# Zero products in small TensorE tiles, ahead of the first gram of a delta-rule recurrence kernel

## The diff under test

Two buffers are set to zero by VectorE at the start of its stream. TensorE waits for them and then issues products of zeros into PSUM banks 0 to 4 before its wait for the constants: 352 float32 products of 32 or 64 rows and 32 to 64 columns, 32 to 64 elements wide, which go round two, four or sixteen places of the array; then 16 products of 64 rows, 8 of 128 rows and again 12 of both kinds, 512 wide, in fp32r (float32 in one record); then 12 of 128 rows, 64 wide. Nothing reads what they write, and the first real product of each bank comes behind them in TensorE's order. The rest of the kernel is as before.

```diff
--- before.py
+++ after.py
@@ -160,6 +160,8 @@
         s_rows = sb("s_rows", [E3, 2, SLOTS, E3])
         y_rows = sb("y_rows", [128, 2, 2 * E3])
         y_t = sb("y_t", [E3, 2, SLOTS, PT])
+        warm = sb("warm", [128, 128])
+        warm_r = sb("warm_r", [128, 512], F32R)
 
         bank = [ctx.enter_context(nc.psum_tensor(f"bank{n}", [128, 512], F32)) for n in range(8)]
         p_b, p_ds, p_tr, p_ga, p_gr, p_y = bank[0:3], bank[3], bank[4], bank[5], bank[6], bank[7]
@@ -169,6 +171,7 @@
         ld_v = [sem(f"ld_v{x}") for x in range(3)]
         ld_kb, ld_r, ld_rm, st_y = ([sem(f"{n}{x}") for x in range(2)] for n in ("ld_kb", "ld_r", "ld_rm", "st_y"))
         consts = sem("consts")
+        warm_set = sem("warm_set")
         prod_done = sem("prod_done")
         ends_done = sem("ends_done")
         scale_done = sem("scale_done")
@@ -535,6 +538,35 @@
                               start=k == 0 and h == 0, stop=True, skip_group_check=True)
                 last.then_inc(y_done, 1)
 
+            def tiles(count, rows, cols, width, order):
+                for i in range(count):
+                    r, c, b = order[i % len(order)]
+                    mm(bank[b][c:c + cols, 0:width], warm[r:r + rows, 0:cols], warm[r:r + rows, 0:width],
+                       start=True, stop=True, skip_group_check=True)
+
+            pe.wait_ge(warm_set, 2)
+            tiles(128, 32, 32, 40, ((0, 0, 0), (32, 32, 0), (64, 64, 0), (96, 96, 0)))
+            tiles(32, 32, 32, 40, ((0, 0, 0), (64, 64, 0)))
+            tiles(32, 64, 64, 32, ((0, 0, 0), (0, 64, 0), (64, 0, 1), (64, 64, 1)))
+            tiles(32, 64, 64, 64, ((0, 0, 0), (0, 64, 0), (64, 0, 1), (64, 64, 1)))
+            tiles(32, 64, 40, 40, ((0, 0, 0), (0, 64, 0), (64, 0, 1), (64, 64, 1)))
+            tiles(32, 64, 32, 40, ((0, 0, 0), (64, 64, 0), (0, 32, 0), (64, 96, 0)))
+            tiles(32, 32, 64, 40, ((0, 0, 0), (32, 0, 1), (64, 64, 0), (96, 64, 1)))
+            tiles(32, 32, 32, 32, tuple((32 * i, 32 * ((i + j) % 4), j) for j in range(4) for i in range(4)))
+            for i in range(16):
+                at = 64 * (i % 2)
+                mm(bank[2 + i % 2][:, :], warm_r[at:at + 64, 0:128], warm_r[at:at + 64, :],
+                   start=True, stop=True, skip_group_check=True)
+            for i in range(8):
+                mm(bank[2 + i % 2][:, :], warm_r[:, 0:128], warm_r[:, :], start=True, stop=True, skip_group_check=True)
+            for i in range(4):
+                for at in (0, 64):
+                    mm(bank[2 + at // 64][:, :], warm_r[at:at + 64, 0:128], warm_r[at:at + 64, :],
+                       start=True, stop=True, skip_group_check=True)
+                mm(bank[4][:, :], warm_r[:, 0:128], warm_r[:, :], start=True, stop=True, skip_group_check=True)
+            for i in range(12):
+                mm(bank[2][:, 0:64], warm_r[:, 0:128], warm_r[:, 0:64], start=True, stop=True, skip_group_check=True)
+
             pe.wait_ge(consts, N_CONSTS)
             for t in TURNS:
                 for name, k, x in steps(t):
@@ -566,6 +598,8 @@
         @block.vector
         def _(dve):
             copy = nc.vector.tensor_copy
+            nc.vector.memset(warm[:, :], 0.0).then_inc(warm_set, 1)
+            nc.vector.memset(warm_r[:, :].bitcast(F32), 0.0).then_inc(warm_set, 1)
 
             def scan(k, half):
                 if half == 0:
```

## What the kernel has to compute

```python
def _attn_ref(r, k, v, w, a, b):           # 4 x 8 heads, 768 steps, head size 40
    state = np.zeros((B, H, D, D), dtype=np.float32)
    for t in range(S):
        y[:, :, t] = np.einsum('bhd,bhde->bhe', rt, state)
        Sa = np.einsum('bhde,bhe->bhd', state, at)
        state_decay = state * wt[:, :, None, :] - np.einsum('bhd,bhe->bhde', Sa, bt)
        state = state_decay + np.einsum('bhd,bhe->bhde', vt, kt)

def _moe_ref(x, w_gate, w_val, w_out):     # 3072 tokens, 320 -> 1536 -> 320
    gate = 1.0 / (1.0 + np.exp(-(x @ w_gate)))
    return (gate * (x @ w_val) @ w_out).astype(np.float32)

def _moe2_ref(x, w1, w2, w3, w_out):       # 320 -> 768 -> 320
    h = np.maximum(np.maximum(x @ w1, x @ w2), x @ w3)
    return (h @ w_out).astype(np.float32)
```

## Baseline

| | us |
|---|---|
| median of 3 runs | 1186.9 |
| lowest and highest run | 1175.24, 1191.12 |
| profiled execution, its own time | 1180.27 |
| its span | 1178.6 |
| TensorE busy (matmul) | 1059.9 (90%) |
| VectorE, ScalarE, GpSimd busy | 538.6, 386.1, 218.5 |
| mean granted TensorE clock | 0.93 |

### Profiler output for the unedited kernel

How to read it: one execution, slowest core, us unless ns; L and a number is a source line. 1 busy time by engine, 2 the same in 40 slices (tenths; PEclk the granted TensorE clock), 3 DMA queues, 4 the chain that set the end, 5 groups by cost and what they waited for, 6 DMA issues and landing times. The chain is left out here.

```text
span 1178.6 us, 21599 instructions
## 1 busy us (share of the span) xinstructions
PE 1059.9 (90%) x8784; PEld 883.1 (75%) x8784; DVE 538.6 (46%) x947; ACT 386.1 (33%) x809; POOL 218.5 (19%) x383
## 2 busy tenths in 40 slices
PE   3355989899999999879999999999997999999998
PEld 2245767778777777758888888888885888888887
DVE  4646767666765544356232323223324533433432
ACT  3434535455544433244222222222223311211221
POOL 1292926548082450000000000000000000000000
PEclk9555989999988999889999999999999999999999
DMA  5461344435432232463000110000000300000000
GB/s 139 105 145 39 91 107 107 109 85 130 115 76 61 55 77 66 113 186 92 1 28 1 42 38 1 1 0 0 0 0 6 99 23 1 23 23 1 22 23 22
DMA packets 53112, 66.22 MB, mean 56 GB/s; under 512 B 19929, under 2 KB 40665, under 8 KB 53025
## 3 DMA queue, kind: packets, MB, share of 16 engines
q1 hardware_dynamic: 53025, 65.00, 21.6%
HBM read 57.12 MB, written 7.86 MB: 55 GB/s over the span
## 5 line engine op out<-in xcount | busy, mean ns | idle before, releaser
L1119 DVE TENSOR_TENSOR hid<-gate,gbank 128x512 f32<-128x512 f32 x72 | 49.5, 687 | 203.6 <-ACT gate L1065 203.6
L360 POOL TENSOR_TENSOR inv_step<-lab,inv 128x30 f32<-128x30 f32 (+9 forms) x180 | 103.2, 573 | 198.5 <-ACT inv L713 184.8
L502 PE MATMUL bank<-a_m,lent_w 120*128 120x192 f32 (+1 forms) x288 | 78.0, 406 | 61.9 <-DVE lent_w L607 27.2
L850 PE MATMUL mbank<-x_hi,w_hi 128*128 128x512 f32 x324 | 127.5, 393 | 6.7 <-DVE w_lo L1304 6.7
L850 PE MATMUL mbank<-x_hi,w_lo 128*128 128x512 f32 x324 | 126.8, 391 | 0.0
L1065 ACT ACTIVATE gate<-gbank 128x512 f32<-128x512 f32 x72 | 43.1, 598 | 225.9 <-PE gbank L850 225.9
L368 POOL TENSOR_TENSOR inv<-inv,inv_step 128x30 f32<-128x30 f32 (+9 forms) x180 | 111.2, 618 | 14.1
L502 PEld LDWEIGHTS bank<-a_m,lent_w 120*128 120x128 f32 (+1 forms) x288 | 56.7, 242 | 72.7 <-issue 43.9
L1321 DVE TENSOR_TENSOR hid<-hid,mbank 128x512 f32<-128x512 f32 x72 | 49.5, 687 | 96.9 <-PE mbank L850 93.8
L850 PE MATMUL gbank<-x_hi,g_hi 128*128 128x512 f32 x216 | 84.9, 393 | 8.0 <-DVE v_lo L1099 8.0
L850 PE MATMUL mbank<-x_lo,w_hi 128*128 128x512 f32 x216 | 85.2, 394 | 0.0
(11 more groups left out here) (129 smaller groups left out, 2016.0 us busy)
## 6 DMA issues: line engine op xcount, KB each, us to landing
lent_x<-w_in SPq DMA_DIRECT2D x12, 742.5 KB, 5.9
lent_w<-kb_in SPq DMA_DIRECT2D x12, 720.0 KB, 6.5
r_m<-rm_in SPq DMA_DIRECT2D x24, 360.0 KB, 3.7
a_t<-a_in SPq DMA_DIRECT2D x12, 360.0 KB, 3.9
r_t<-r_in SPq DMA_DIRECT2D x11, 360.0 KB, 6.3
vu_rows<-v_in SPq DMA_DIRECT2D x24, 160.0 KB, 5.6
out<-o_sb SPq DMA_DIRECT2D x6, 640.0 KB, 3.2
x<-y_t SPq DMA_DIRECT2D x48, 60.0 KB, 2.6
```

The lines of the kernel that those rows point to most:

```text
L360: product = nc.gpsimd.tensor_tensor(part, column, row, op=ALU.mult)
L502: last = mm(p_ga[:, pos * cols:pos * cols + cols], kb_t[0:hd, k % 2, slot_of(g, par, pos), :], a_m[0:hd, n % 2, 2 * par + pos, 0:cols], st ...
L850: last = mm(out, w, x, start=n == 0, stop=n == len(seq) - 1)
L1119: nc.vector.tensor_tensor(hid[:, m % 2, :], gate[:, m % 2, :], p_val[m % 2][:, :], op=ALU.mult).then_inc(hid_done, 1)
```

## Measured

The edit cost 1.3% of the run time.

| | before | after |
|---|---|---|
| median of 10 runs | 1186.84 us | 1195.33 us |
| lowest and highest run | 1171.72, 1195.65 | 1191.27, 1216.87 |
| profiled execution, its own time | 1180.27 | 1204.54 |
| its span | 1178.6 | 1202.8 |

The ratio after to before is 1.0132, with a 95% interval of 1.0087 to 1.0177: slower by 1.3%, about 15.7 us (0.0132 x 1187), with an interval of 10 to 21 us.

The account below looks back on a forecast made before the run. The prediction took a lead-in chain to the first inverse, not an engine, as the bound: 1186.9 us plus 20 of delay minus 3 given back, about 1203 us, range 1188 to 1220.

Parts of the forecast that it names:

- Delay beyond 15.45 us goes one for one to the inverse: Lead-in: zero products running past TensorE's free 15.45 us delay GpSimd's inverse, turned at 95.49 us, equally; nothing behind has slack.
- The length of the block: Zero products before the first gram: begun at 1.5 us, they end near 35 us, 20 us after the gram's old start.
- The small records: Start of the zero products: 704 float32 records in 32x32 and 64x64 tiles take 17 to 30 us, say 22.
- The fp32r part: End of the zero products: 36 wide products take 9 us, or up to 19 at low clock; with 12 narrow ones, 12.
- Given back, 3 us by gram steps at the high clock: First gram after the block: with the clock high, four steps of 1.62 us shorten by about 0.7 us each.
- the low clock in the second pair's grams: After the first grams: TensorE idles 7 us in the next scans and its clock is low again, as before.
- Small tiles do little for the clock: Small zero products: they hardly raise TensorE's clock, which stood at 0.50 through 100 to 110 us with 9.93 of 10 busy.
- The total: Whole kernel: 1186.9 + 20 - 3, about 1203 us, 1.4% slower, inside 2%.

## Review

### Why the prediction was right, and which of its terms were not

**The main cause.** The kernel became slower because the block of zero products takes longer than the time in which TensorE has nothing to do. It runs from 1.67 to 39.25 us, the first gram could have started at 15.45 us, and what follows is a chain with no idle time to give: the gram started 23.6 us late, gram steps at the high clock gave back 2.9 us, and the first inverse, for which the solves wait, was turned (its transpose began) 20.75 us late. Two runs bound this from both sides. With the same array work in a quarter of the instructions the block ended in time for a first gram at 20.4 us, the inverse was turned 2.1 us late, and the ratio to before was 0.998 (0.985 to 1.012). With no zero product but the first gram held back by 21.5 us, the inverse was turned 21.6 us late and the ratio was 1.016 (1.000 to 1.032).

**Delay beyond 15.45 us goes one for one to the inverse: right.** The forecast had the chain from the first gram to the inverse without slack. From the first gram to the turned inverse there are 80.0 to 80.2 us in the kernel before, in the one with the delay alone, in the one with small products alone and in the one with fp32r products alone, and 77.2 us in each of the three whose first gram ran at the high clock. That nothing behind the inverse takes up the delay either is not shown: the intervals of the times are too wide for it.

**The length of the block, forecast to end near 35 us: close, by luck, as errors of both signs offset each other.** The small records were taken as 22 us and took 16.1: the price came from tiles that take turns at two places of the array, 48 records in 1.81 us, while 223 records that go round four places took 3.95 us, 18 ns each. The fp32r part was taken as 12 us and took 10.0. Its price of 389 ns for a 512-wide product was the length of one record from start to end, not the distance to the next: eight of them in a row took 2.14 us, and in the gated layer 443 records start in 100 us, some 225 ns each. The whole still took 10.0 us, since the first slots ran at the low clock and the last eight, in which a pair of 64 rows and a product of 128 rows alternate, took 3.4 us, over 0.4 us a slot. What was left out altogether is 11.5 us of stalls in which TensorE had no instructions. Sum: 16.1 + 11.5 + 10.0 = 37.6 us for the 34 forecast, so the block ended at 39.25 us.

**The stalls are instruction packets that come late behind the input loads.** For the second stall this is shown: with all instructions kept but the second set of loads held back, the packet came some 5 us earlier, the stall of 4.5 us vanished and the first gram started 5.8 us earlier. That instructions are what is short is shown by a quarter of them, with the same array work, which left no stall (the block then has 448, about as many as ran ahead of the first stall). The first stall, 5.9 us beside the first set of loads, stayed at 5.6 us there; that it has the same cause rests on its packet, which came while the loads held 93% of the DMA engines.

**Given back, 3 us by gram steps at the high clock: right, 2.9 us,** and so was the low clock in the second pair's grams, 1.62 us a step, after 7.3 us of idle.

**"Small tiles do little for the clock": this step was wrong, at no cost here.** It was read from turn 0 of the kernel before, where TensorE was busy 9.93 of 10 us at a granted clock of 0.50 (1.2 GHz). In the changed kernel the small records indeed ran at the low clock, which rose only at 31.6 us, under the fp32r products. In three other runs the clock rose to its high level (2.4 GHz) on small tiles alone: with the fp32r products left out and with the second loads held back one kind of record took 200 ns where the changed kernel has 265, and with a quarter of the instructions the 16 fp32r products behind the small ones took 2.11 us for 3.19. Why they did not raise it in the changed kernel is open: its stalls are one candidate, but with the second loads held back the same first 223 records raised it once, and later the clock stood at 0.50 for 7.9 us with TensorE busy for 7.67 of them.

**The total: 15.7 us measured, 10 to 21 by its interval, against 17 forecast and 20.75 up to the inverse.** The chain's number lies at the upper edge of the interval. By the medians of all runs the difference is 8.5 us, half the forecast, and the median of 1195.3 us lies 8 us under the forecast 1203 (whose terms add up to 1204); that 15.7 and 17 agree so well is in part luck. What lies behind the inverse has the same 8624 TensorE records in each kernel and took 1083.1 us in the trace before, 1086.6 in the trace after, and 1084.4, 1092.4 and 1095.5 in those with a quarter of the instructions, with the small products alone and with the fp32r products alone. This scatter of 12 us goes along with TensorE's stretches at the low clock: its mean granted clock there is 0.96 in the trace before, 0.95 in the traces of 1086.6 and 1084.4 us, and 0.94 in the last two, and its busy time grows alike, from 1023.9 to 1036.2 us. The two further traces, with the delay alone and with the second loads held back, took 1095.7 and 1100.0 us there, at 0.95 and 0.94, but are of executions among the longest of their kernels. The 3.5 us by which the traces before and after differ there are within that scatter. Whether the lead-in changes how these stretches fall, which could make the mean of many runs 5 us less than the chain says, was not tried and stays open. One thing on record speaks for an influence on the clock: over a whole execution the kernel before was granted more than 0.938 in 13 of its 19 executions beside the experiments, up to 0.979, and the one with the delay alone in two of four, but no execution of any kernel with zero products was. What that is worth in time is not clear: executions of the kernel before at 0.961 and at 0.925 took 1192.2 and 1186.6 us.

### What to carry to other kernels

Filler work for an idle engine is free only up to the moment at which its first real instruction could start, and the engine must run on it right to that moment, without a stall shortly before: a block that ended 2.9 us early left the first gram at the low clock, so did one that ran up to the gram but had stalled for 1.84 us just before, and one that overran by 5 us at the high clock came out 2.1 us late. Price such a block by records and by what must be fetched for them, and not by array time alone: here few and wide products did the same with a quarter of the instructions, beside input loads above all. Take the price of a record from how many start in a stretch, since the mean length of overlapping records is not the distance between them.

### What the runs showed of the hardware

- TensorE ran 223 small records (447 instructions with their weight loads) and then stopped for 5.9 us until its next packet of instructions had come. After that a stall could come every 256 instructions, one packet's worth: 4.5 and 5.3 us long with the input loads in flight, none to 1.8 us without.
- 32x32 float32 records, 40 wide, that go round four places took 18 ns each at the low clock (223 in 3.95 us); at two places it was some 33 ns from start to start (64 in 2.1 us). Two fp32r products of 64 rows and 512 columns side by side took the time of one of 128 rows: 16 in 2.11 us, 8 of 128 rows in 2.14 us. The Trainium skill, "TensorEngine Tiling (Array Packing)", section "Key Properties", says that different tiles can run in parallel, and both rows agree. The Trainium skill, "TensorE: Matmul & The Clock Gate", section "Wait — 56ns, not 53.3ns?", has a floor of about 25 ns from one start to the next, however narrow a product is; 223 records in 3.95 us, round four places, are below it, and the measurement decides.
- With the fp32r products alone, which ended at 13.0 us, the granted clock was 0.50 from 14.0 to 24.1 us, and the first gram, 2.9 us behind them, took 1.62 us a step; with no gap between block and gram, and no stall in the block's last microseconds, it took 0.90 us. With the small products alone there was no gap either, but a stall of 1.84 us before the last 97 records, and it took 1.65 us. The Trainium skill, "TensorE: Matmul & The Clock Gate", section "What's actually happening", says that the clock rises under steady activity and is given up after an idle stretch, which agrees.
